# One windowed-attention and two-expert-layer kernel: gate and value products of seven token groups issued as one 512-column and one 256-column matmul per weight tile, and a changed start

## What was changed

For the 84 slots of groups 1 to 7 (`wide`), the two matmuls that use the same high weights, one on the high and one on the low tokens, become one matmul of 512 columns; the third, low weights by high tokens, stays at 256 columns and adds to the first half of the bank. The gate now has bank 0 and the value bank 1 in all slots, where each slot had one bank for both. VectorE adds the two halves of a bank with a `tensor_reduce` (`add_gates`, `add_vals`), and the low part of the hidden rows goes from VectorE to GpSimd in these slots. In the first and last group the matmuls keep their form and use the first half of each bank. GpSimd's placing of rows is spread, one indirect transfer a slot. At the start, the second tile's keys and queries are loaded ahead of the values, the third block's values come in two half-row sets from the buffers of plain tiles, which leaves out the loads of two mixed tiles, and the idle matmuls stand at other places.

```diff
+        def wide(c):
+
+            return FC <= c < LAST - FC
+
+        def row_of(c):
+
+            return 0 if wide(c) else c % 2
+
...
@@ -541,17 +555,16 @@
 
             sp.dma_start(kT[:, 0], k[0, :, 0]).then_inc(k_first, 16)
             sp.dma_start(kT[:, 2], k[0, :, 1]).then_inc(k_in[0], 16)
-            load_mixed(0)
+            load_k(1)
+            load_q(1)
             load_v(0)
-            load_k(1)
             load_first()
             load_weights(0)
             load_weights(1)
             load_k(2)
             load_q(2)
-            load_mixed(1)
+            load_mixed(2)
             load_v(2)
-            load_mixed(2)
             load_weights(2)
             load_k(3)
             load_q(3)
+            def h_low(c):
+                r = c % 2
+                pool.wait_ge(h_hi, c + 1)
+                pool.tensor_tensor(hr[:, r, 1], gate[:, 0], hr[:, r, 0].bitcast(F32), ALU.subtract).then_inc(h_lo, 1)
+
...
@@ -736,22 +754,30 @@
                 pool.indirect_dma_start(out[:, :], bass.IndirectOffsetOnAxis(row_no(m)[0:n], 0), y_s[0:n, m % 2], None,
                                         compute_op=ALU.add).then_inc(scattered[m % 2], 16)
 
+
+            pool.wait_ge(scaled_first, OPEN)
             split_out(0)
             split_out(1)
             for s in range(LAST):
+                if wide(s):
+                    h_low(s)
                 if (n := stage(s, -17, SUM_LATE)) is not None:
                     scale(n)
                 if (f := at_slot(s, 1, -SPLIT_AHEAD, FC)) is not None:
                     split_out(f)
                 if s == FC // 2:
                     constants()
-                if s == 2 * FC:
+                if s == FC - 2:
 
                     for t in range(TT - 2, TT + 2):
                         pool.dma_start(x2_rows[t * P:(t + 1) * P, :].rearrange("p (a n) -> p a n", n=P), zero_rows
                                        ).then_inc(pads_zeroed, 16)
-                if (g := at_slot(s, FC, 2 * FC + 2, EARLY)) is not None:
-                    place_rows(g)
+
+                for i in range(2 * CH):
+                    if (g := at_slot(s, FC, 2 * FC + 2 + i, EARLY - 1)) is not None:
+                        place_rows(g, [i])
+                if s == 2 * FC + 2 + FC * (EARLY - 1):
+                    place_rows(EARLY - 1)
                 if s == LAST - 8:
                     gather(0)
                     gather(1)
@@ -859,8 +885,10 @@
             def values(n):
                 c0, c1 = keys(n)
                 pe.wait_ge(pT_done, n + 1)
-                if n == 3:
+                if n in (2, 3):
                     pe.wait_ge(v1_in, 16)
+                elif n == 0:
+                    pe.wait_ge(v_in, 16)
                 elif n % 2:
                     pe.wait_ge(v_in, 16 * max(n // 2, 1))
                 else:
@@ -870,7 +898,21 @@
                 elif n >= 2:
                     pe.wait_ge(x_lo, n - 1)
                 pe.nop(nofuse=True)
-                rows = v_nat1 if n == 3 else v_nat if n % 2 else v_mix
+                if n == 2:
+
+                    for rows, r0, r1 in ((v_nat1, 0, WIN), (v_nat, WIN, P)):
+                        if r0:
+                            pe.wait_ge(half_done, 1)
+                        for c in range(GP):
+                            i, j = divmod(c, 2)
+                            for h in range(2):
+                                mm = pe.matmul(ps_x(n)[h * HD:(h + 1) * HD, c * WIN:(c + 1) * WIN],
+                                               rows[r0:r1, (2 * c + h) * HD:(2 * c + h + 1) * HD],
+                                               pT[r0:r1, 2 * i + h, j * WIN:(j + 1) * WIN], start=(r0 + c == 0), stop=(r0 > 0),
+                                               skip_group_check=True)
+                        mm.then_inc(pv_done if r0 else half_done, 1)
+                    return
+                rows = v_nat1 if n == 3 else v_nat if n % 2 or n == 0 else v_mix
                 for c in range(GP):
                     i, j = divmod(c, 2)
                     for h in range(2):
@@ -885,17 +927,24 @@
                     pe.wait_ge(gv_lo, f + 1)
                 if f == 0:
                     pe.wait_ge(x_lo, 4 * (g + 1))
-                if c >= 2:
-                    pe.wait_ge(h_done, c - 1)
-                else:
-                    pe.wait_ge(masked, OPEN - 1)
                 for m in range(2):
-                    o = ps_g[f % 2][:, m * GT:(m + 1) * GT]
+                    if c == 0:
+                        pe.wait_ge(masked, OPEN - 1)
+                    elif wide(c - 1):
+                        pe.wait_ge(vals_added if m else gates_added, c - FC)
+                    else:
+                        pe.wait_ge(h_done if m else gate_done, c)
                     for kk in range(KC):
-                        for n, (w, x) in enumerate(((m, 0), (m, 1), (2 + m, 0))):
-                            mm = pe.matmul(o, gv_w[:, f, w, kk], xr[:, g % 2, x, kk], start=(m + kk + n == 0),
-                                           stop=(kk == KC - 1 and n == 2), skip_group_check=True)
-                mm.then_inc(gv_done, 1)
+                        if wide(c):
+                            pe.matmul(ps_g[m].rearrange("p (a n) -> p a n", a=2), gv_w[:, f, m, kk], xr[:, g % 2, :, kk],
+                                      start=(kk == 0), stop=False, skip_group_check=True)
+                        else:
+                            for x in range(2):
+                                pe.matmul(ps_g[m][:, 0:GT], gv_w[:, f, m, kk], xr[:, g % 2, x, kk], start=(kk + x == 0),
+                                          stop=False, skip_group_check=True)
+                        mm = pe.matmul(ps_g[m][:, 0:GT], gv_w[:, f, 2 + m, kk], xr[:, g % 2, 0, kk], start=False,
+                                       stop=(kk == KC - 1), skip_group_check=True)
+                    mm.then_inc(gv_done if m else gates_up, 1)
 
             def out_rows(c):
                 g, f = divmod(c, FC)
@@ -1025,16 +1074,16 @@
             idle(WARM)
             scores(0)
             scores(1)
+            idle(3)
             scores(2)
-            idle(5)
+            idle(1)
             turn_p(0)
             scores(3)
             values(0)
-            idle(3)
+            idle(1)
             turn_p(1)
             idle(4)
             values(1)
-            idle(3)
             turn_p(2)
             idle(3)
             values(2)
@@ -1175,18 +1223,21 @@
                 act.copy(gv_f[:, f, 0], gv_raw[:, f % 2].rearrange("p m k n -> p (m k n)")).then_inc(gv_hi, 1)
 
             def gates(c):
-                r = c % 2
-                act.wait_ge(gv_done, c + 1)
-                if c >= 2:
-                    act.wait_ge(h_lo, c - 1)
-                act.activation(gate[:, r], ps_g[r][:, 0:GT], ACT.Tanh, scale=0.5).then_inc(gate_done, 1)
+                r = row_of(c)
+                if wide(c):
+                    act.wait_ge(gates_added, c - FC + 1)
+                else:
+                    act.wait_ge(gates_up, c + 1)
+                    if c >= 2:
+                        act.wait_ge(h_lo, c if wide(c - 1) else c - 1)
+                act.activation(gate[:, r], gate[:, r] if wide(c) else ps_g[0][:, 0:GT], ACT.Tanh, scale=0.5).then_inc(gate_done, 1)
 
             def h_high(c):
                 r = c % 2
                 act.wait_ge(h_done, c + 1)
                 if c >= 2:
                     act.wait_ge(hr_used, c - 1)
-                act.copy(hr[:, r, 0], gate[:, r]).then_inc(h_hi, 1)
+                act.copy(hr[:, r, 0], gate[:, row_of(c)]).then_inc(h_hi, 1)
 
             def y_copy(g):
                 act.wait_ge(hr_used, (g + 1) * FC)
@@ -1437,17 +1488,31 @@
                 dve.tensor_tensor(gv_f[:, f, 1], gv_raw[:, f % 2].rearrange("p m k n -> p (m k n)"),
                                   gv_f[:, f, 0].bitcast(F32), ALU.subtract).then_inc(gv_lo, 1)
 
+            def add_gates(c):
+                dve.wait_ge(gates_up, c + 1)
+                dve.wait_ge(h_lo, c)
+                dve.tensor_reduce(gate[:, 0], ps_g[0].rearrange("p (a n) -> p n a", a=2), AX.X, ALU.add).then_inc(gates_added, 1)
+
+            def add_vals(c):
+                dve.wait_ge(gv_done, c + 1)
+                dve.wait_ge(h_done, c)
+                dve.tensor_reduce(gate[:, 1], ps_g[1].rearrange("p (a n) -> p n a", a=2), AX.X, ALU.add).then_inc(vals_added, 1)
+
             def h_rows(c):
-                r = c % 2
+                r = row_of(c)
+                if wide(c):
+                    dve.wait_ge(vals_added, c - FC + 1)
+                else:
+                    dve.wait_ge(gv_done, c + 1)
                 dve.wait_ge(gate_done, c + 1)
 
-                dve.scalar_tensor_tensor(out=gate[:, r], in0=gate[:, r], scalar=1.0, in1=ps_g[r][:, GT:2 * GT],
+                dve.scalar_tensor_tensor(out=gate[:, r], in0=gate[:, r], scalar=1.0, in1=gate[:, 1] if wide(c) else ps_g[1][:, 0:GT],
```

(30 more changed lines are left out.)

## What the kernel has to compute

```python
def _attn_ref(q, k, v):                      # 4 x 8 heads, 576 positions, 64 wide, window 64
    scores = scale * np.matmul(q, k.transpose(0, 1, 3, 2))
    scores = np.where((rel >= 0) & (rel < window), scores, -1e9)
    ...
    return np.matmul(attn, v)

def _moe_ref(x, w_gate, w_val, w_out):       # x 2304x512, w_gate and w_val 512x1536, w_out 1536x512
    gate = 1.0 / (1.0 + np.exp(-(x @ w_gate)))
    val = x @ w_val
    return (gate * val @ w_out).astype(np.float32)

def _moe2_ref(x, w_gate, w_noise, noise, w1, w2):   # 8 experts, 512x1024 and 1024x512
    noisy_logits = x @ w_gate + np.log1p(np.exp(x @ w_noise)) * noise
    ... top 2 of 8, softmax of the two ...
            h = np.maximum(x[mask] @ w1[e], 0.0)
            out[mask] += top2_w[mask, k, None] * (h @ w2[e])
```

## The kernel as it stood

| | |
|---|---|
| median of 3 runs | 1008.01 us (1006.02 to 1008.7) |
| the profiled execution, its own time | 1006.3 us |
| its span | 1004.6 us |
| its mean granted TensorE clock | 0.996 |
| TensorE matmul busy (share of the span) | 985.9 us (98%) |
| VectorE busy | 438.2 us (44%) |
| ScalarE busy | 366.8 us (37%) |
| GpSimd busy | 337.9 us (34%) |

### Profiler output for the unedited kernel

One profiled execution on the slowest core, in us unless ns is written; L12 is line 12 of the kernel. 1 busy time (PEld: TensorE's weight loads), 2 busy tenths in 40 slices (PEclk: granted clock), 3 DMA queues, 4 the chain that ended last, 5 costly groups with the idle time before them and its releaser, 6 DMA issues. The chain is left out here.

```text
span 1004.6 us, 18621 instructions
## 1 busy us (share of the span) xinstructions
PE 985.9 (98%) x7173; PEld 894.3 (89%) x7173; DVE 438.2 (44%) x1207; ACT 366.8 (37%) x906; POOL 337.9 (34%) x317
## 2 busy tenths in 40 slices
PE   8999999999999999999999999999999999999994
PEld 7999898989989898999999899898898989898983
DVE  5663353452544345263445434443534434444410
ACT  6543343334324333431344433433434333343410
POOL 3880022120211213020012324573827273745211
PEclk9999999999999999999999999999999999999998
DMA  7654253242524324240234251773636464564312
GB/s 244 204 176 123 83 158 106 74 132 85 148 85 124 109 72 139 85 116 23 105 95 149 37 143 34 188 163 78 155 84 149 96 156 112 138 134 110 57 19 35
DMA packets 82970, 113.55 MB, mean 113 GB/s; under 512 B 19264, under 2 KB 45888, under 8 KB 82880
## 3 DMA queue, kind: packets, MB, share of 16 engines
q1 hardware_dynamic: 69104, 84.76, 28.6%
q0 software_dynamic: 13344, 27.05, 13.6%
q10 hardware_dynamic: 432, 0.52, 0.2%
HBM read 83.52 MB, written 28.77 MB: 112 GB/s over the span
## 5 line engine op out<-in xcount | busy, mean ns | idle before, releaser
L896 PEld LDWEIGHTS bank<-xr,wr 128*128 128x128 f32 x2592 | 325.0, 191 | 9.6 <-issue 0.8
L896 PE MATMUL bank<-xr,wr 128*128 128x256 f32 x2592 | 327.7, 283 | 0.4 <-issue 0.4
L997 PE MATMUL bank<-wr 128*128 128x256 f32 (+1 forms) x1536 | 223.7, 306 | 0.6 <-DVE wr L1573 0.4
L997 PEld LDWEIGHTS bank<-wr 128*128 128x128 f32 x1536 | 221.3, 190 | 2.1 <-DVE wr L1573 0.7
L717 POOL DMA_INDIRECT arena<-x_rows,shared x120 | 130.3, 1086 | 143.5 <-DVE v_nat L1560 95.3
L913 PE MATMUL bank<-wr,hr 128*128 128x512 f32 x648 | 174.9, 405 | 0.0
L1182 ACT ACTIVATE arena<-bank 128x256 f32<-128x256 f32 x108 | 41.2, 382 | 264.5 <-PE bank L896 264.4
L913 PEld LDWEIGHTS bank<-wr,hr 128*128 128x128 f32 x648 | 113.8, 188 | 26.9 <-issue 5.8
L1444 DVE SCALAR_TENSOR_TENSOR arena<-arena,bank 128x256 f32<-128x256 f32 x108 | 45.4, 420 | 208.1 <-ACT arena L1182 201.9
L1013 PE MATMUL bank<-wr 128*128 128x512 f32 (+1 forms) x576 | 133.1, 391 | 0.0
L1013 PEld LDWEIGHTS bank<-wr 128*128 128x128 f32 (+1 forms) x576 | 104.9, 183 | 24.7
(11 more groups left out here) (143 smaller groups left out, 738.4 us busy)
## 6 DMA issues: line engine op xcount, KB each, us to landing
arena<-moe_w SPq DMA_DIRECT2D x40, 512.0 KB, 3.9
arena<-moe_w SPq DMA_DIRECT2D x96, 128.0 KB, 5.0
p_rows<-arena SPq DMA_DIRECT2D x28, 256.0 KB, 2.1
v_nat<-p_rows SPq DMA_DIRECT2D x112, 64.0 KB
arena<-gv SPq DMA_DIRECT2D x12, 512.0 KB, 4.0
out<-zeros POOLq DMA_DIRECT2D x20, 256.0 KB, 3.2
x_rows<-arena SPq DMA_DIRECT2D x9, 512.0 KB, 4.4
arena<-v SPq DMA_DIRECT2D x34, 128.0 KB, 3.4
```

The source lines that it names most:

```text
L896: mm = pe.matmul(o, gv_w[:, f, w, kk], xr[:, g % 2, x, kk], start=(m + kk + n == 0), stop=(kk == KC - 1 and n == 2), skip_group_check=True)
L997: mm = pe.matmul(ps_h[u % 2][:, 0:n], w1_r[e % 2][:, a, kk, f * P:(f + 1) * P], xT[p][:, b, kk, 0:n], start=(kk + x == 0), stop=(kk == KC ...
```

## Forecast, written ahead of the run

The prediction took TensorE, busy for 98% of the span, to bound the kernel. From 1008 us it took 9 for joined matmuls, added 1 for waits and took 0.5 for the start: 999.5 us, range 992 to 1006.

## Measured

The kernel now needs 0.56% less time.

| | before | after |
|---|---|---|
| median of 6 runs each | 1007.95 us (1006.02 to 1008.70) | 1002.04 us (1001.99 to 1002.43) |
| the profiled execution | 1006.3 us, span 1004.6 us | 1002.3 us, span 1000.5 us |
| ratio after / before | | 0.9944, 95% interval 0.9931 to 0.9957 |

The change is worth 5.9 us. The two profiled executions differ by only 4.1 us of span, since the profiled one of before is among its quickest; that gap turns out to be part of the answer.

A forecast was written before the change was run, and what follows sets the result against it.

The forecast's parts named there:

- The matmuls: Wide slots' gate and value: two 256-column matmuls cost 13 ns more than one of 512; 84 x 8 pairs give 9 us.
- the waits: TensorE waiting for the gate's bank until VectorE has added its halves: 1 us allowed in all.
- the start: Kernel start: scores waited 1.98 us for keys that now come earlier; much is hidden by other chains, so 0.5 us gained.
- two streams elsewhere in the kernel: Single-size matmul streams: 94.0 / 768 = 122 ns for 256 columns, 88.9 / 384 = 231 ns for 512.
- the plain slot: Dense-layer slot, 4.25 us = 24 of 256 and 6 of 512; with 107 ns between sizes, 120 and 227 ns.
- some 2 us of cover: After the gate's last matmul, TensorE's value half (1.4 us) and output product (1.4 us) hide VectorE's 0.69 us addition.
- the slots with VectorE's routing chains: Only slots also holding VectorE's longest routing chains come close to making TensorE wait; 1 us allowed in all.
- The strongest way to the other side: VectorE, slowed beside GpSimd, holds the gate bank back 0.2 us in each of 84 slots: 17 us, 1016 us; slower 0.10.
- GpSimd's low part: Wide slots: costs near the 0.61 us of GpSimd's 256-column multiply and ends before TensorE asks for it.
- 98% busy TensorE: Whole kernel: TensorE is busy for 98% of the span, so the change gains what it takes from TensorE's stream.

## Afterwards

### Why the prediction was right in direction and range, and which steps missed

The forecast was 999.5 us (992 to 1006); the kernel takes 1002.04 us. Faster was right, by 5.9 us instead of 8.5, but all three terms of the sum were off. The matmuls and the waits were forecast 4.5 and 1.4 us too favourably and the start 2.9 us too low, so that the total came nearer than its terms: that part is luck.

**The main cause.** The larger share of the gain is the start. With the new start alone, all slots unchanged, the kernel took 1004.76 us where the kernel before took 1008.15 us, 3.4 us less; with the new matmuls alone it took 1006.18 us, 2.0 us less. In the old start TensorE's clock often rises late; filling the old start's gap with idle matmuls, and nothing else, gave 1.9 us.

**The start: forecast 0.5 us, measured 3.4 us.** The step said that most of the 2 us wait for the second tile's keys was hidden by other chains, so that little would come of ending it. It left out TensorE's clock. In every trace TensorE starts at the lower level, 1.2 GHz. In the five traces whose start has no wait of over 0.6 us, the clock's record begins at the upper level, 2.4 GHz, at 5.6 to 7.6 us. In the three with a wait of 1.6 to 2.2 us for keys or queries, from 5.9 us on, it begins at 6.3 us (the traced run of before), at 11.1 us (keys first alone) and at 14.0 us (the kernel with only the slots changed). There sixteen matmuls took 1.13 us instead of 0.67 us, and the first gate matmul started at 22.87 us; in the trace of before it was 20.33 us, in that of after 18.62 us. Eight calls of idle matmuls put in the gap of the kernel before, with every load where it was, made it 1.9 us faster (1006.74 against 1008.61 us), though they pushed the first gate matmul 0.4 us later than in the traced run of before: a late rise of the clock therefore costs most runs about 2.3 us, shown by adding work. That most runs of before rise late is inferred from their times, as the only trace of it rose early and took 1006.3 us, against medians of 1008.0 to 1008.6 us. From 1006.3 us down to 1004.76 us with the new start alone is another 1.5 us, near the 1.3 us by which the first gate matmul came earlier (19.05 against 20.33 us), both with an early rise. The change closes the gap with earlier keys and three idle calls in it. Keys and queries first alone, without the idle calls, left 1.6 us of idle time and a late rise in its trace, and gave 1007.63 us, no change beyond its interval. Why the clock rises early in some runs across the gap, and late in others, stays open.

**The matmuls: forecast 13 ns for each pair, measured 6 to 7.** The step took two streams elsewhere in the kernel, 122 ns for 256 columns and 231 ns for 512, and checked them on the plain slot with 107 ns for 256 further columns. The mechanism was right, fewer matmuls for the same columns, but the saving was mis-sized: in the new stream, where the two sizes alternate, a 256-column matmul takes 120 ns and a 512-column one 234 ns, so joining two saves 6 ns. Issuing each 512-column matmul of the changed kernel as two of 256, with nothing else touched, made it 4.5 us slower, 6.7 ns for each of the 672 pairs. Forecast 9 us, measured 4.5 us. A price from a stream of one size did not carry over: 512-column matmuls alone follow one another every 228 ns, and that figure would have given 12 ns. Nor was the plain slot a second witness for 13 ns: the two streams differ by 109 ns, not 107, and with 109 ns the slot gives 120 and 229 ns, a saving of 11 ns.

**The waits: forecast 1 us, measured 2.4 to 2.8 us.** The step saw that the single gate bank is free only after VectorE's addition, counted some 2 us of cover, and named the slots with VectorE's routing chains as the ones that come close. That was the right place, and it was too small. In six slots at group ends the addition comes 2.1 to 2.3 us after the gate's last matmul, since eight small steps stand ahead of it in VectorE's order. In the one looked at closely, one of these steps is stretched to 0.96 us beside a multiply of GpSimd, and VectorE had waited 1.0 us for a tanh behind two table loads of 1.28 us on ScalarE; what each of the two adds was not measured. Moving that one addition ahead of the small steps brought the kernel from 1002.04 to 999.67 us and the 84 slots from 407.32 to 404.48 us. The strongest way to the other side, a delay of 0.2 us in every slot, did not come: in the other slots the additions take the forecast 0.69 us and are hidden. GpSimd's low part took 0.74 us where 0.61 was forecast, and no wait of TensorE for it is listed.

**The sum.** Start 3.4, matmuls 4.5, waits -2.4, each from the run that changed this one thing, make 5.5 us, against 5.9 measured; 0.3 us of the rest stands in the last group (51.38 to 51.10 us), whose cause was not looked into. The forecast was 0.5 + 9 - 1 = 8.5 us. What was said of the 98% busy TensorE held for the slots: the 84 slots fell from 409.45 to 407.32 us, which is, to 0.5 us, what the joined matmuls saved less the waits, and the layer behind them took the same 465.5 us.

### What to carry to other kernels

Joining matmuls that share their weights saves only the part of each that does not grow with its columns: take that part from a stream with the same neighbours, and not from one of a single size or from an assumed rate for the columns. When two buffers become one, look in each slot for the latest moment at which the releasing engine comes to it, behind everything else in its order; the worst slot, and not the average, has to be covered, and moving one releasing instruction ahead of a chain of small ones can give back a third of the change's gain and more (here 2.4 us on 5.9). Before trusting one trace, hold its time against the median of the runs: a profiled run quicker than the median can hide a cost that most runs pay. And look at when the clock's record begins: a gap in the first microseconds that looks harmless in one trace can come with a late rise of TensorE's clock in others, and filling it with idle matmuls is a cheap test.

### What the runs showed of the hardware

- TensorE began at its lower clock in all eight traces: the first twelve idle matmuls took 2.8 us, where ten take 1.2 us at the upper level. The record of the granted clock began, at the upper level, at 5.6 to 7.6 us in the five traces with at most 0.6 us of waiting behind 5.9 us, and at 6.3, 11.1 and 14.0 us in the three that waited 2.0, 1.6 and 2.2 us there. The profile lists the time ahead of that entry as 1.00, though the matmuls ran at half speed.
- 512 columns cost 234 ns between matmuls of 256 columns at 120 ns, all with 128x128 weights at the granted clock of 1.00: joining two of 256 saves 2.5% of their time. In a stream of 512-column matmuls alone they cost 228 ns.
- A VectorE addition that reads PSUM kept its 0.69 us while GpSimd was at work, where a 128x16 step with two SBUF operands went from 0.18 to 0.96 us.
